# Nine weight-block subtractions move from VectorE to GpSimd in a fused linear-attention and two-MLP kernel

## The chip, the cores and the metric

The kernel runs on one core of a Trainium2 chip. The metric is the device time of one execution in microseconds, the median of several runs. A core has five engines that run their own instruction streams and meet at semaphores: TensorE (PE in the profile; its weight loads are PEld), VectorE (DVE), ScalarE (ACT), GpSimd (POOL) and SyncE (SP), which issues the DMAs here. SBUF is the on-chip memory, PSUM the memory that TensorE writes its results to.

## What is computed

```python
def _attn_ref(q, k, v, f_logit):          # B, H, S, D = 4, 8, 768, 48
    f = 1.0 / (1.0 + np.exp(-f_logit))
    for t in range(S):
        state = f[:, :, t, :, None] * state + np.einsum('bhd,bhe->bhde', k[:, :, t], v[:, :, t])
        y[:, :, t] = np.einsum('bhd,bhde->bhe', q[:, :, t], state)

def _moe_ref(x, w_gate, w_val, w_out, rms_g):     # 3072 tokens, 384 -> 1536 -> 384
    xn = x / np.sqrt(np.mean(x * x, axis=-1, keepdims=True) + 1e-06) * rms_g
    g = xn @ w_gate
    return g * (1.0 / (1.0 + np.exp(-g))) * (xn @ w_val) @ w_out

def _moe2_ref(x, w_in, w_out):                    # 384 -> 2048 -> 384
    h = x @ w_in
    g = np.where(h >= 1, h, np.where(h <= -1, 0.0, (h + 1) ** 2 / 4))
    return g @ w_out
```

The output of the attention, laid out as 3072 rows of 384, goes through the first MLP and then through the second.

## The kernel before

**Tiles.** The 3072 tokens are 24 chunks of 128 (the attention's unit) and 8 tiles of three chunks (384 tokens, the gated MLP's unit). The attention of tile 0 runs first, by itself, up to about 32 us. Then, for each tile, the gated MLP of that tile runs with the attention of the following tile woven in between its blocks; from about 500 us on the second MLP runs by itself, on tiles of 512 tokens.

**Matrix products in two parts.** Products are made from rounded values: a number x is kept as a high part (x rounded to fp32r) and a low part, the rest x - high. A product of w and x is then three: high x high, low x high and high x low. ScalarE makes the high parts (a copy into `high`), VectorE the rests (a subtraction into `low`).

**Weight blocks.** The gated MLP runs over JB = 12 blocks of 128 hidden columns; a block of weights (gate, value and output parts) is 128 x 1152 fp32. Blocks are loaded once, by SyncE's `load_wb(j)`, into one of five places in `staging` (the name in the profile is x_all); a load from block 5 on waits until the rest of the block five before it is made (`w_lo_ready`, j - 4). ScalarE's `split_wb(j)` (L760) makes the high part, VectorE's `split_wb(j)` (L1112, the instruction is L1115) the rest. High and low parts stay in SBUF for all eight tiles, so this is done once, before and during the MLP of tile 0: VectorE makes the rest of block 0 ahead of the MLP, those of blocks 1 and 2 in its first step (j = 0), and that of block j + 2 behind `use_value(0, j)` in steps j = 1 to 9. TensorE's `gate(i, j)` waits for `w_lo_ready` at j + 1.

**A step of the gated MLP.** TensorE: `gate(i, j)`, `value(i, j)` (nine matmuls of 384 columns each, L540), `project_out(i, j - 1)` (nine, L562 and L566), with pieces of the following tile's attention between. ScalarE: a sigmoid of the gate (L770), the high part of h (L775). VectorE: `use_gate` (L1123, gate times sigmoid), `use_value` (L1129, times value), `rest_h` (L1134). TensorE starts the gate of block j + 1 only when `use_gate(i, j)` has freed the bank.

**The second tile's attention.** While tile 0 is in the MLP, the three chunks 3, 4 and 5 are made by `second_tile`, a table of slots (three slots a step; one chunk every nine slots), each engine with its own. For chunk n on VectorE: `decay_after` (four scans, L903), `decay_k` (L937 and L940), `decay_upto` (L915, L918, L920, four scans L925), `decay_q` (L944, which completes `qd`), `decay_state` (L967), `mask_scores` (L975), `update_state` (L982), `normalise` (L988), `rest_x` (L1013). Of these, L903, L915, L925, L937, L940, L944 and L967 read two tensors in SBUF, and so do `rest_h` and `split_wb`; the others read one in PSUM. TensorE's scores (L422) of a chunk wait for `qd` and `kd`.

**GpSimd.** After setting constants, it has one loop over the 24 chunks: wait for the sum of squares of a chunk (`ssq_ready`, from ScalarE, L700), add eps (L389), raise to the power -1/2 (L392). `normalise` waits for the result. Of the second tile, the roots are those of chunks 3, 4 and 5.

Each engine runs its list strictly in the order of the code.

Of the kernel before, what the change touches and what calls it, by code (L numbers as in the profile page):

```python
# [17 lines left out]
F32 = mybir.dt.float32  # L18
F32R = mybir.dt.float32r
ALU = mybir.AluOpType  # L20
# [15 lines left out]
CT = 3  # L36
# [6 lines left out]
NCH = NT * CT  # L43
KM = DM // P
JB, JC = FB // P, FC // P
WB = 3 * DM
# [5 lines left out]
CARRIED = 2 * CT  # L52
# [5 lines left out]
STAGES = NT - CT  # L58
# [3 lines left out]
AHEAD = 3  # L62
# [6 lines left out]
def build(nc, qkf, v, v_rows, rms_g, wb, wc, out, y_rows, kd_dram, x_dram):  # L69
    ctx = ExitStack()  # L70
    with ctx:
# [6 lines left out]
        def sem(name):  # L78
            return ctx.enter_context(nc.semaphore(name))
# [4 lines left out]
        w_hi, w_lo = (x[:, 0:NW] for x in (high, low))  # L84
# [12 lines left out]
        staging = x2_all[:, :, :].rearrange("p k t -> p (k t)")  # L97
# [58 lines left out]
        w_hi_ready = sem("w_hi_ready")  # L156
        w_lo_ready = sem("w_lo_ready")
# [71 lines left out]
        def wc_due(j):  # L229


            first, last = max(j - 2, 0) * WB // WC, max(j - 1, 0) * WB // WC
            return range(first, JC if j == JB else last)
# [3 lines left out]
        with nc.Block() as block:  # L237
# [135 lines left out]
            @block.gpsimd  # L373
            def _(pool):
                nc.gpsimd.memset(minus_half[:, :], -0.5).then_inc(consts_ready, 1)
                nc.gpsimd.memset(eps_col[:, :], EPS).then_inc(consts_ready, 1)
                nc.gpsimd.memset(causal[:, :], 1.0).then_inc(consts_ready, 1)
                nc.gpsimd.memset(ident[:, :], 0.0).then_inc(consts_ready, 1)
                pool.wait_ge(consts_ready, 4)
                nc.gpsimd.affine_select(out=ident[:, :], in_=ident[:, :], compare_op=ALU.not_equal, fill=1.0,  # L380
                                        base=0, pattern=[[-1, P]], channel_multiplier=1).then_inc(consts_ready, 1)
                seen = causal[:, :].rearrange("s (j t) -> s j t", t=HP)
                for h, parts in enumerate((seen[0:HP, 0::2, :], seen[HP:P, 0:2, :])):
                    pool.wait_ge(consts_ready, 5 + h)
                    nc.gpsimd.affine_select(out=parts, in_=parts, compare_op=ALU.is_ge, fill=0.0, base=0,
                                            pattern=[[0, 2], [1, HP]], channel_multiplier=-1).then_inc(consts_ready, 1)
                with pool.Fori(0, NCH) as n:
                    pool.wait_ge(ssq_ready, n + 1)
                    nc.gpsimd.tensor_tensor(mean[:, :], ssq[:, :], eps_col[:, :], ALU.add)\  # L389
                        .then_inc(mean_ready, 1)  # L390
                    pool.wait_ge(mean_ready, n + 1)
                    nc.gpsimd.tensor_tensor(rstd[:, :], mean[:, :], minus_half[:, :], ALU.pow)\  # L392
                        .then_inc(rstd_ready, 1)


            @block.tensor
# [496 lines left out]
            def _(dve):  # L893
# [98 lines left out]
                def find_least():  # L992
                    dve.wait_ge(least_ready, NCH + 1)
                    nc.vector.tensor_reduce(least[:, NP:NP + 1], least[:, 0:NP], AX_X, ALU.min)\
                        .then_inc(least_ready, 1)

                def check_least():

                    dve.wait_ge(least_turned, 1)
                    nc.vector.tensor_reduce(general[:, 0:1], ta[0:1, 0:P], AX_X, ALU.min).then_inc(least_ready, 1)  # L1000
                    dve.wait_ge(least_ready, NCH + 3)
                    nc.vector.tensor_scalar(flag, general[:, 0:1], SMALLEST, None, ALU.is_lt).then_inc(flag_ready, 1)
# [109 lines left out]
                def split_wb(j):  # L1112
                    s = CT + j % STAGES
                    dve.wait_ge(w_hi_ready, j + 1)
                    nc.vector.tensor_tensor(w_lo[:, j * WB:(j + 1) * WB],  # L1115
                                            staging[:, s * WB:(s + 1) * WB],
                                            w_hi[:, j * WB:(j + 1) * WB].bitcast(F32), ALU.subtract)\
                        .then_inc(w_lo_ready, 1)

                def use_gate(i, j):  # L1120

                    dve.wait_ge(sig_ready, i * JB + j + 1)
                    nc.vector.tensor_tensor(h_buf[:, j % 2, :], gate_ps[:, 0:N], act_buf[:, :], ALU.mult)\  # L1123
                        .then_inc(gate_used, 1)

                def use_value(i, j):
                    dve.wait_ge(gate_used, i * JB + j + 2)
                    dve.wait_ge(val_made, i * JB + j + 1)
                    nc.vector.tensor_tensor(h_buf[:, j % 2, :], val_ps[:, 0:N], h_buf[:, j % 2, :], ALU.mult)\  # L1129
                        .then_inc(h_ready, 1)  # L1130

                def rest_h(i, j):
                    dve.wait_ge(h_hi_ready, i * JB + j + 1)
                    nc.vector.tensor_tensor(h_lo[:, j % 2, :], h_buf[:, j % 2, :],  # L1134
                                            h_hi[:, j % 2, :].bitcast(F32), ALU.subtract).then_inc(h_lo_ready, 1)
# [6 lines left out]
                def gated_mlp(i, following, split=False, attention=attention):  # L1142
                    for j in range(JB):
                        if following is not None:
                            attention(following, 3 * j)
                        if j > 0:
                            rest_h(i, j - 1)
                        if j == 0:
                            if split:
                                split_wb(REST_LATE[0])  # L1150
                            use_gate(i, j)
                        if following is not None:
                            attention(following, 3 * j + 1)
                        if j > 0:
                            use_gate(i, j)
                        if following is None and j == 0:
                            find_least()
                        use_value(i, j)
                        if split and j == 0:
                            split_wb(REST_LATE[1])  # L1160
                        if split and 0 < j <= JB - AHEAD:
                            split_wb(j + AHEAD - 1)
                        if following is not None:
                            attention(following, 3 * j + 2)
                        elif j == 0:
                            check_least()
                        elif j == 1:
                            split_x2(0)
                        else:
                            for jc in wc_due(j):  # L1170
                                split_wc(jc)
                    rest_h(i, JB - 1)
                    if following is None:
                        for jc in wc_due(JB):
                            split_wc(jc)

                def split_wc(j):
                    dve.wait_ge(wc_hi_ready, j + 1)
                    nc.vector.tensor_tensor(w_lo[:, j * WC:(j + 1) * WC], wc_stages[j % len(wc_stages)],
                                            w_hi[:, j * WC:(j + 1) * WC].bitcast(F32), ALU.subtract)\  # L1180
                        .then_inc(wc_lo_ready, 1)

                def split_x2(i):
                    dve.wait_ge(x2_hi_ready, i + 1)
                    nc.vector.tensor_tensor(x2_lo[:, (i + 1) % 2, :, :], x2_wide[:, i, :, :], x2_hi[:, (i + 1) % 2, :, :].bitcast(F32),
                                            ALU.subtract).then_inc(x2_lo_ready, 1)
# [56 lines left out]
                normalise(2)  # L1243
                rest_x(0, 2, val_ps)
                gated_mlp(0, 1, split=True, attention=second_tile)
                with dve.Fori(1, NT - 1) as i:
                    gated_mlp(i, i + 1)
                gated_mlp(NT - 1, None)
                dve.wait_ge(wc_lo_ready, JC)
                with dve.Fori(0, NT2 - 1) as i:  # L1250
# [322 lines left out]
```

## Time and profile before

| | |
|---|---|
| median of 3 runs | 945.03 us |
| lowest, highest | 944.8, 945.62 us |
| profiled execution | 945.48 us |
| its span, first to last instruction | 943.7 us |
| TensorE busy | 931.7 us (99%) |
| VectorE busy | 575.7 us (61%) |
| ScalarE busy | 333.1 us (35%) |
| GpSimd busy | 20.7 us (2%) |
| mean granted TensorE clock | 0.999 of full speed |

A row of a timeline gives the start and the duration in us, the engine, the line of the code, the operation, output <- inputs, the shapes, the number of instructions merged and, in brackets, how long the engine had been idle and what it waited for. Instructions of one engine overlap a little, since one is read in while the one before is written out. A row of waits gives what waited, for what, and then the total, the number and the longest in us.

### The profile page before, as it was taken

Reading aid. Unit: us, or ns where it says so; the run is one execution under the profiler, and the core shown is the slowest. Engines: PE = TensorE matmul, PEld = TensorE weight load, DVE = VectorE, ACT = ScalarE, POOL = GpSimd, SP = SyncE. Lnnn points to the kernel's source line nnn. Section 1 sums busy time; section 2 is a strip of 40 time slices with the busy share of each in tenths; the row PEclk is TensorE's granted clock in tenths of the full one; section 3 lists DMA queues with packets and bytes.
Section 4 is the critical chain, followed back from the end, with each engine's and each line's share of the span. In section 5 each row is a group of like instructions: output and inputs, shape, how many; then the busy total and the mean of one; then the engine's idle time right before and its main releaser. Section 6 shows DMA issues by size and latency. Waiting matters only on the chain.

```text
span 943.7 us, 20083 instructions
## 1 busy us (share of the span) xinstructions
PE 931.7 (99%) x7909; PEld 848.9 (90%) x7909; DVE 575.7 (61%) x1126; ACT 333.1 (35%) x586; POOL 20.7 (2%) x59
## 2 busy tenths in 40 slices
PE   7999999999999999999999999999999999999998
PEld 6899999999999999999999988888888888888886
DVE  7788676666757657766666655545455445555453
ACT  3454232333223223233324444333333333333433
POOL 1000000000000000000000000000000000000000
PEclk9999999999999999999999999999999999999999
DMA  6642332242222323322332300000000000000000
GB/s 236 213 148 69 100 112 91 80 122 89 88 90 89 115 80 108 109 83 94 122 99 69 118 1 1 0 33 0 0 33 0 33 0 0 33 0 0 34 1 34
DMA packets 50274, 64.39 MB, mean 68 GB/s; under 512 B 13888, under 2 KB 41152, under 8 KB 50240
## 3 DMA queue, kind: packets, MB, share of 16 engines
q1 hardware_dynamic: 50096, 63.79, 21.1%
q8 instruction: 24, 0.39, 0.2%
q10 hardware_dynamic: 144, 0.13, 0.0%
q14 instruction: 10, 0.08, 0.0%
HBM read 50.92 MB, written 12.98 MB: 68 GB/s over the span
## 4 chain that ended last, share of the span: by engine, by line
PE 96%; DVE 2%; DMA 1%; issue 1%; ACT 1%; POOL 0%; DVEq 0%; POOLq 0%
PE gate_ps L540 16%; PE val_ps L540 16%; PE acc L616 13%; PE val_ps L604 10%; PE gate_ps L604 10%; PE acc L562 10%; PE acc L620 7%; PE acc L566 5%; PE pair_ps L422 2%; PE y_ps L455 2%; PE y_ps L471 2%; PE pair_ps L460 1%; DMA raw<-qkf_dram 1%; PE acc L513 1%; DVE after L903 1%
## 5 line engine op out<-in xcount | busy, mean ns | idle before, releaser
L831 ACT ACTIVATE raw<-raw,columns 128x512 f32<-128x512 f32 x96 | 69.3, 722 | 155.3 <-DVE raw L1193 155.3
L616 PE MATMUL acc<-high,low 128*128 128x512 f32 x282 | 109.8, 389 | 0.0
L616 PE MATMUL acc<-high 128*128 128x512 f32 x282 | 109.7, 389 | 0.0
L562 PE MATMUL acc<-high,low 128*128 128x384 f32 x288 | 96.2, 334 | 0.0
L562 PE MATMUL acc<-high 128*128 128x384 f32 x288 | 96.2, 334 | 0.0
L775 ACT ACTIVATE high<-h_buf 128x384 fp32r<-128x384 f32 x96 | 50.4, 525 | 129.5 <-DVE h_buf L1129 129.5
L770 ACT ACTIVATE act_buf<-gate_ps 128x384 f32<-128x384 f32 x96 | 47.2, 491 | 133.1 <-PE gate_ps L540 133.1
L838 ACT ACTIVATE high<-qd 128x512 fp32r<-128x512 f32 x96 | 60.7, 632 | 73.1 <-DVE qd L1198 73.1
L1193 DVE TENSOR_SCALAR raw<-val_ps 128x512 f32<-128x512 f32 x48 | 33.2, 691 | 77.0 <-PE val_ps L604 77.0
L620 PE MATMUL acc<-low,high 128*128 128x512 f32 x282 | 79.2, 389 | 0.0
L1129 DVE TENSOR_TENSOR h_buf<-val_ps,h_buf 128x384 f32<-128x384 f32 x96 | 53.5, 558 | 31.1 <-PE val_ps L540 29.8
L1193 DVE TENSOR_SCALAR raw<-gate_ps 128x512 f32<-128x512 f32 x48 | 33.1, 689 | 61.9 <-PE gate_ps L604 61.7
L1139 DVE TENSOR_TENSOR low<-qd,high 128x512 fp32r<-128x512 f32 x96 | 65.7, 684 | 5.7 <-ACT high L838 5.1
L540 PE MATMUL gate_ps<-high 128*128 (+1 forms) x288 | 67.7, 342 | 0.5 <-DVE h_buf L1123 0.5
L1123 DVE TENSOR_TENSOR h_buf<-gate_ps,act_buf 128x384 f32<-128x384 f32 x96 | 52.4, 546 | 25.5 <-ACT act_buf L770 24.9
L540 PE MATMUL val_ps<-high 128*128 (+1 forms) x288 | 67.1, 340 | 0.0
L540 PE MATMUL gate_ps<-low,high 128*128 (+1 forms) x288 | 65.4, 334 | 0.0
L540 PE MATMUL gate_ps<-high,low 128*128 (+1 forms) x288 | 65.4, 334 | 0.0
L566 PE MATMUL acc<-low,high 128*128 128x384 f32 x288 | 65.4, 334 | 0.0
L540 PE MATMUL val_ps<-high,low 128*128 (+1 forms) x288 | 65.4, 334 | 0.0
L540 PE MATMUL val_ps<-low,high 128*128 (+1 forms) x288 | 65.4, 334 | 0.0
L616 PEld LDWEIGHTS acc<-high 128*128 128x128 f32 x282 | 52.9, 188 | 11.2
(129 smaller groups left out, 1812.5 us busy)
## 6 DMA issues: line engine op xcount, KB each, us to landing
raw<-qkf_dram SPq DMA_DIRECT2D x22, 768.0 KB, 4.5
x_all<-wb_dram SPq DMA_DIRECT2D x12, 576.0 KB, 4.7
v_sb<-v_dram SPq DMA_DIRECT2D x24, 192.0 KB, 2.4
v_early<-v_dram SPq DMA_DIRECT2D x24, 192.0 KB, 2.5
kd_turn_dram<-after SPq DMA_DIRECT2D x18, 256.0 KB, 2.9
kd<-kd_turn_dram SPq DMA_DIRECT2D x72, 64.0 KB, 2.0
out_dram<-x_all SPq DMA_DIRECT2D x5, 768.0 KB, 3.8
x_turn_dram<-x_all SPq DMA_DIRECT2D x18, 192.0 KB, 1.9
```

The source lines that it names most:

```text
L540: mm = pe.matmul(bank[:, 0:N], wb_part(w, j, part, k), x[:, par, k, :], start=(k == 0 and x is x_hi and w is w_hi), stop=(k == KM - 1 and ...
L562: pe.matmul(acc[:, m, 0:N], wb_part(w, j, 2, m), h_hi[:, j % 2, :], start=(j == 0 and w is w_hi), stop=False)
L566: mm = pe.matmul(acc[:, m, 0:N], wb_part(w_hi, j, 2, m), h_lo[:, j % 2, :], start=False, stop=(j == JB - 1))
L604: mm = pe.matmul(t[:, 0:N2], wc_part(w, j, 0, k), x[:, (i + 1) % 2, k, :], start=(k == 0 and x is x2_hi and w is w_hi), stop=(k == KM - 1 ...
L616: pe.matmul(acc[:, m, 0:N2], wc_part(w, j, 1, m), h2_hi[:, j % 2, :], start=(j == 0 and w is w_hi), stop=False)
L620: mm = pe.matmul(acc[:, m, 0:N2], wc_part(w_hi, j, 1, m), h2_lo[:, j % 2, :], start=False, stop=(j == JC - 1))
L831: nc.scalar.activation(act2_buf[:, j % 2, :], act2_buf[:, j % 2, :], ACT.Square, bias=half_col[:, :], scale=0.5).then_inc(square_ready, 1)
L838: nc.scalar.activation(h2_hi[:, j % 2, :], h2_buf[:, j % 2, :], ACT.Copy)\
L1123: nc.vector.tensor_tensor(h_buf[:, j % 2, :], gate_ps[:, 0:N], act_buf[:, :], ALU.mult)\
L1129: nc.vector.tensor_tensor(h_buf[:, j % 2, :], val_ps[:, 0:N], h_buf[:, j % 2, :], ALU.mult)\
L1139: nc.vector.tensor_tensor(h2_lo[:, j % 2, :], h2_buf[:, j % 2, :], h2_hi[:, j % 2, :].bitcast(F32), ALU.subtract).then_inc(g_lo_ready, 1)
L1193: nc.vector.tensor_scalar(act2_buf[:, j % 2, :], t[:, 0:N2], 1.0, -1.0, ALU.min, ALU.max)\
```

## The change

GpSimd gets a `split_wb` of its own: it waits for the rest of the block before (`w_lo_ready` at j) and for the high part of its block (`w_hi_ready` at j + 1), subtracts, and raises `w_lo_ready`. Its program is now: the roots of chunks 0 to 2; the rests of blocks 3, 4 and 5; the root of chunk 3; blocks 6, 7 and 8; the root of chunk 4; blocks 9, 10 and 11; the root of chunk 5; then the loop over chunks 6 to 23. VectorE keeps blocks 0 to 2, and its nine calls for blocks 3 to 11 go. What ScalarE, TensorE and SyncE run is the same.

```diff
-                with pool.Fori(0, NCH) as n:
+
+                def root(n):
                     pool.wait_ge(ssq_ready, n + 1)
                     nc.gpsimd.tensor_tensor(mean[:, :], ssq[:, :], eps_col[:, :], ALU.add)\
                         .then_inc(mean_ready, 1)
                     pool.wait_ge(mean_ready, n + 1)
                     nc.gpsimd.tensor_tensor(rstd[:, :], mean[:, :], minus_half[:, :], ALU.pow)\
                         .then_inc(rstd_ready, 1)
+
+                def split_wb(j):
+                    s = CT + j % STAGES
+                    pool.wait_ge(w_lo_ready, j)
+                    pool.wait_ge(w_hi_ready, j + 1)
+                    nc.gpsimd.tensor_tensor(w_lo[:, j * WB:(j + 1) * WB],
+                                            staging[:, s * WB:(s + 1) * WB],
+                                            w_hi[:, j * WB:(j + 1) * WB].bitcast(F32), ALU.subtract)\
+                        .then_inc(w_lo_ready, 1)
+
+                for n in range(CT):
+                    root(n)
+                for c in range(CT):
+                    for j in range(AHEAD + c * CT, AHEAD + (c + 1) * CT):
+                        split_wb(j)
+                    root(CT + c)
+                with pool.Fori(CARRIED, NCH) as n:
+                    root(n)
...
@@ -1158,8 +1177,6 @@
                         use_value(i, j)
                         if split and j == 0:
                             split_wb(REST_LATE[1])
-                        if split and 0 < j <= JB - AHEAD:
-                            split_wb(j + AHEAD - 1)
```

In the new file the lines of VectorE up to this place have numbers higher by 19 (L944 is L963), and those behind it by 17.

On GpSimd, from the end of the constants to the loop, the program was this (`columns` holds the sums, means and roots):

```order
L387 UNCONDITIONAL_BRANCH
L387 ISA
L389 ISA
L389 TENSOR_TENSOR columns<-columns 128x1
L392 TENSOR_TENSOR columns<-columns 128x1
```

and it is now, from the root of chunk 2 on (`low` is the rests, `x_all` the staged weights, `high` the high parts):

```order
L390 TENSOR_TENSOR columns<-columns 128x1
L393 TENSOR_TENSOR columns<-columns 128x1
L400 TENSOR_TENSOR low<-x_all,high 128x1152 x3
L390 TENSOR_TENSOR columns<-columns 128x1
L393 TENSOR_TENSOR columns<-columns 128x1
L400 TENSOR_TENSOR low<-x_all,high 128x1152 x3
```

Each root of the second tile has three subtractions ahead of it.

On VectorE, from the last subtraction that stays (block 2) to the `decay_q` of chunk 3, the program was:

```order
L1115 TENSOR_TENSOR low<-x_all,high 128x1152
L903 SCALAR_TENSOR_TENSOR after<-raw 128x127 x4
L1134 TENSOR_TENSOR low<-h_buf,high 128x384
L937 TENSOR_TENSOR kd<-raw,after 128x2x128
L940 TENSOR_TENSOR kd<-raw,after 128x2x2x64
L1123 TENSOR_TENSOR h_buf<-gate_ps,act_buf 128x384
L1129 TENSOR_TENSOR h_buf<-val_ps,h_buf 128x384
L1115 TENSOR_TENSOR low<-x_all,high 128x1152
L915 TENSOR_TENSOR whole<-raw,after 128x4
```

and it is now:

```order
L1134 TENSOR_TENSOR low<-x_all,high 128x1152
L922 SCALAR_TENSOR_TENSOR after<-raw 128x127 x4
L1153 TENSOR_TENSOR low<-h_buf,high 128x384
L956 TENSOR_TENSOR kd<-raw,after 128x2x128
L959 TENSOR_TENSOR kd<-raw,after 128x2x2x64
L1142 TENSOR_TENSOR h_buf<-gate_ps,act_buf 128x384
L1148 TENSOR_TENSOR h_buf<-val_ps,h_buf 128x384
L934 TENSOR_TENSOR whole<-raw,after 128x4
```

The subtraction behind `use_value` (that of block 3) is gone; nothing ahead of `use_gate(0, 1)` has moved.

## Rows read from the trace of the kernel before

**Rows 1.** The page: busy us of each engine, and the clock in 40 slices.
```profile
PE 931.7 (99%) x7909; PEld 848.9 (90%) x7909; DVE 575.7 (61%) x1126; ACT 333.1 (35%) x586; POOL 20.7 (2%) x59
...
PEclk9999999999999999999999999999999999999999
```

**Rows 2.** Stretch, busy us of PE, PEld, DVE, ACT, POOL, clock, DMA, GB/s.
```profile
32.00:102.00 70.00, 69.77 (x787) 67.10 (x787) 59.16 (x121) 31.65 (x57) 2.24 (x6) 1.00 0.38 125
```

**Rows 3.** TensorE's waits from 32 to 102 us, all of them.
```profile
PE gate_ps L540 <- DVE h_buf L1123: 0.2, 1, 0.2
```

**Rows 4.** VectorE's groups writing `low`: ns min/median/max, first and last start.
```profile
L1115 DVE TENSOR_TENSOR low<-x_all,high x12: 1346/1348/1360, 28.1 to 86.4; 128x1152 fp32r<-128x1152 f32 x12
```

**Rows 5.** Timeline of GpSimd: constants, then adds of the root.
```profile
0.81 0.10 POOL L375 MEMSET columns<- 128x1 f32 x1 [0.29 <-POOLq L1563]
...
0.88 0.26 POOL L377 MEMSET causal<- 128x192 f32 x1
...
1.51 0.29 POOL L380 TENSOR_SCALAR_AFFINE_SELECT ident<-ident 128x128 f32<-128x128 f32 x1 [0.24 <-POOL ident L378]
...
14.57 0.82 POOL L389 TENSOR_TENSOR columns<-columns 128x1 f32<-128x1 f32 x1 [12.05 <-ACT xs L700]
...
28.72 0.80 POOL L389 TENSOR_TENSOR columns<-columns 128x1 f32<-128x1 f32 x1 [5.95 <-ACT xs L700]
...
74.10 0.19 POOL L389 TENSOR_TENSOR columns<-columns 128x1 f32<-128x1 f32 x1 [17.10 <-ACT xs L700]
```

**Rows 6.** GpSimd's groups of instructions: busy us, mean ns, idle before.
```profile
L389 POOL TENSOR_TENSOR columns<-columns 128x1 f32<-128x1 f32 x24 | 5.8, 242 | 453.9 <-ACT xs L700 453.9
```

**Rows 7.** Timeline of VectorE beside the adds at 14.57 and 28.72.
```profile
14.99 1.36 DVE L903 TENSOR_TENSOR_SCAN after<-x_all 128x127 f32<-128x127 f32 x4
...
28.12 1.35 DVE L1115 TENSOR_TENSOR low<-x_all,high 128x1152 fp32r<-128x1152 f32 x1
```

**Rows 8.** Timeline of VectorE while tile 0 is in the MLP.
```profile
38.51 0.53 DVE L1134 TENSOR_TENSOR low<-h_buf,high 128x384 fp32r<-128x384 f32 x1
38.96 0.42 DVE L937 TENSOR_TENSOR kd<-raw,after 128x256 f32<-128x256 f32 x1
...
39.63 0.55 DVE L1123 TENSOR_TENSOR h_buf<-gate_ps,act_buf 128x384 f32<-128x384 f32 x1
...
52.49 1.35 DVE L903 TENSOR_TENSOR_SCAN after<-raw 128x127 f32<-128x127 f32 x4
...
59.04 0.15 DVE L915 TENSOR_TENSOR whole<-raw,after 128x4 f32<-128x4 f32 x1
...
61.96 0.68 DVE L944 TENSOR_TENSOR qd<-raw,qd 128x512 f32<-128x512 f32 x1
...
79.88 0.68 DVE L944 TENSOR_TENSOR qd<-raw,qd 128x512 f32<-128x512 f32 x1
```

**Rows 9.** Timeline of ScalarE: rounding of blocks 3, 5, 6, 7, 8 and 10.
```profile
37.40 1.16 ACT L763 ACTIVATE high<-x_all 128x1152 fp32r<-128x1152 f32 x1
...
50.03 1.15 ACT L763 ACTIVATE high<-x_all 128x1152 fp32r<-128x1152 f32 x1
...
55.99 1.17 ACT L763 ACTIVATE high<-x_all 128x1152 fp32r<-128x1152 f32 x1
...
61.08 1.16 ACT L763 ACTIVATE high<-x_all 128x1152 fp32r<-128x1152 f32 x1
...
68.72 1.15 ACT L763 ACTIVATE high<-x_all 128x1152 fp32r<-128x1152 f32 x1
...
79.00 1.16 ACT L763 ACTIVATE high<-x_all 128x1152 fp32r<-128x1152 f32 x1
```

**Rows 10.** Timeline of TensorE: gate of block 2, scores of chunks 4, 5.
```profile
40.33 0.76 PE L540 MATMUL gate_ps<-high 128*128 128x384 f32 x3 [0.23 <-DVE h_buf L1123]
...
63.61 0.95 PE L422 MATMUL pair_ps<-qd,kd 64*64 64x128 f32 x32
...
81.53 0.95 PE L422 MATMUL pair_ps<-qd,kd 64*64 64x128 f32 x32
```

## The prediction

> **What bounds the kernel now.** I read the page's busy times and slices, the busy times and TensorE's waits of the stretch that the edit touches, and then the timelines of the engines there. TensorE is busy for 931.7 of the span's 943.7 us, VectorE for 575.7 and GpSimd for 20.7, at full clock in every slice [rows 1]. The edit acts only while the first tile goes through the gated MLP with the second tile's attention woven in, some 32 to 102 us. There TensorE is busy for 69.77 of 70.00 us and VectorE for 59.16 [rows 2], and TensorE waits once, 0.23 us for `use_gate(0, 1)` [rows 3]. So the stretch is TensorE's, with VectorE close behind.
>
> How close is what matters. `use_gate(0, 1)` (L1123) starts at 39.63 and TensorE takes up the gate of block 2 at 40.33, late by those 0.2 us: no slack at all [rows 8, 10]. The second tile's `decay_q` (L944) ends at 61.96 + 0.68 = 62.64 and the scores that read it start at 63.61; a period of 17.9 us later it is 80.56 against 81.53 [rows 8, 10]. Slack: 1.0 us each time.
>
> **What is removed.** Nine VectorE subtractions of 128x1152, 1346 to 1360 ns each [rows 4]: 9 x 1.35 = 12.1 us of VectorE. Nothing of it is on TensorE's path. TensorE waits once, and ahead of that `use_gate` stands the subtraction of block 2, which stays on VectorE. So the removal is worth nothing of the time, and 0.2 us at the very most; what hides it is TensorE's own row of matmuls. VectorE gets 1.35 us more slack behind each later block.
>
> **What is added on GpSimd.** Nine subtractions of 128x1152 with both inputs in SBUF. No row shows one, so I bound its length, D. A memset takes 0.10 us for one element per partition and 0.26 for 192, so 0.84 ns an element; an affine_select, with one input, takes 0.29 for 128; the root's add, with two, takes 0.19 for one element [rows 5]. Lower end: both inputs at once at the memset's rate, 0.19 + 1151 x 0.84 ns = 1.2 us. One input after the other: if the affine_select's fixed part is 0.19, an input element costs 0.79 ns and D is 0.19 + 1151 x 1.58 ns = 2.0 us; if it is 0.10, the element costs 1.50 and the second input 0.84 more, and D is 0.19 + 1151 x 2.34 ns = 2.9 us, the upper end. With one input the fixed part should be nearer to the memset's, so I take a value toward the upper end: D = 2.6 us. The Trainium skill (GPSIMD Engine Reference, Performance versus the Vector engine) gives 4497 ns for a two-input fp32 operation of 2048 elements; scaled to 1152 elements, an estimate from that page is 2.5 us, which no run shows yet.
>
> **Is it in time?** The tightest place is block 8: ScalarE has rounded it at 68.72 + 1.15 = 69.87 [rows 9], and the root of chunk 4, which stands behind it on GpSimd, is called for at 74.10 [rows 5]. Even D = 4.2 us fits. The other two roots have more room. SyncE's loads of blocks 8 to 11 now wait for GpSimd's rests of blocks 3 to 6, up to D - 1.35 = 1.3 us later than for VectorE's. That of block 10 waits for the rest of block 5, rounded at 50.03 + 1.15 = 51.18 and so done at 53.8, and ScalarE wants block 10 at 79.00 [rows 9]: 25 us of cover for one load. All three queues cost nothing.
>
> **What the two engines do to each other.** This decides. Of the 24 adds, two take 0.82 and 0.80 us where the others take 0.19, as at 74.10 (24 in all are 5.8 us: 22 x 0.19 + 1.62) [rows 5, 6]. Those two begin while VectorE runs operations with both inputs in SBUF: the add at 28.72 ends at 29.52, with the weight subtraction that ran from 28.12 to 29.47; the one at 14.57 ends at 15.39, in the second of the four scans from 14.99 [rows 5, 7]. So a GpSimd read waits until such a VectorE operation is through. The other direction, VectorE waiting for a long GpSimd read, is in no row, since the adds read one element. Its bounds are nothing, and the rest of D each time VectorE comes to such an operation. The Trainium skill (SBUF — State Buffer, Who interferes with whom) calls the shared ports an exclusive lock, kept for a whole instruction by whoever starts first, and counts VectorE operations with two SBUF inputs against GpSimd operations that read SBUF. The trace bears out half of that rule; by its other half this change has a price, without it none.
>
> I take the block to be mutual, since one direction is seen, and walk through the nine blocks in the times of the old trace. A GpSimd subtraction starts when ScalarE's rounding ends.
> - Block 3: rounded at 37.40 + 1.16 = 38.56 [rows 9], in the middle of `rest_h(0)` (38.51). GpSimd gets in behind it; `decay_k` (L937, both inputs in SBUF) would start at 38.96 and waits for D, and `use_gate(0, 1)` stands behind it [rows 8]. Without slack the stall is D: **2.6 us**.
> - Block 4: VectorE is 1.35 us ahead by then, meets it outside its tight chain and falls back to its old place. Nothing.
> - Block 5: holds the scans of `decay_after` (52.49) from 51.18 to 53.8; they were 1.35 us ahead, end 0.7 late at most, and no TensorE work reads them soon [rows 8, 9]. Nothing. Blocks 8 and 11 are like it.
> - Block 6: rounded at 55.99 + 1.17 = 57.16, GpSimd holds to 59.8, and L915 moves from 59.04 to 59.8. It heads a chain without gaps, so L944 moves from 61.96 to 62.72. Block 7 is rounded at 61.08 + 1.16 = 62.24, so GpSimd is in first, L944 runs from 62.24 + 2.6 = 64.84 to 65.52, and with 0.1 us for the signal the scores start at 65.62 in place of 63.61: **2.0 us** [rows 8 to 10].
> - Blocks 9 and 10: the same a period on. L944 moves from 79.88 to 80.6, block 10 is in at 79.00 + 1.16 = 80.16, L944 ends at 80.16 + 2.6 + 0.68 = 83.44, and the scores start at 83.54 in place of 81.53: **2.0 us** [rows 8 to 10].
>
> Sum: 2.6 + 2.0 + 2.0 = **6.6 us**. Later tiles hide none of it, since TensorE is the bound to the end. The profiled execution took 945.48 us, 1.8 more than its span and 0.45 more than the median of the three runs, 945.03. The sum gives 952.1 for a profiled execution (span 950.3) and 951.6 for the median.
>
> **The rivals.**
> - *VectorE isn't held up*, or only for moments. It has 12 us less to do, TensorE had not waited for it, and the time stays at 945.0, or 0.5 more. For it: the lock is seen in one direction alone. Against it: ports that make GpSimd wait for VectorE should make VectorE wait for GpSimd. The edit then does what it says and nothing comes of it; not slower.
> - *One stall only.* If D is under 2.2 us, L944, at 60.1 + D, is in before block 7's rounding ends at 62.24, and only block 3 costs: D of 1.2 to 2.2, so 946.2 to 947.2.
> - *VectorE keeps the ports through a row of its own operations.* GpSimd comes in behind L940, as `use_gate(0, 1)` goes, and only the later two stalls stay: 949.0. For it: at 14.57 the add stayed out past the start of a further scan.
> - *Ports shared piece by piece.* Operations that overlap stretch; `decay_k`, from 38.96 to 39.63, might double, and TensorE loses 0.7: 945.7.
> - *Faster by over 0.2%.* That is 1.9 us; the edit can win back no more than the 0.2 of rows 3. I see no mechanism and leave it a remainder.
>
> **How the numbers follow.** 0.2%, 1.9 us, is about what a measurement of this kernel can tell from no change. Mutual block with three stalls 0.42: 951.6, and 950.7 to 952.5 for D of 2.3 to 2.9, up to 953.5 with a short stall more. Two stalls 0.08; one stall 0.12, half of it under 0.2%; shared ports 0.08; no block 0.27; faster 0.03. Slower 0.42 + 0.08 + 0.06 = 0.56, same 0.27 + 0.08 + 0.06 = 0.41, faster 0.03. To leave out no more than 0.2, the range has to reach down to the unblocked case: 944.7 to 953.5. The likeliest case's own range is 950.7 to 953.5.
>
> **What would show it.** GpSimd's L400 at 2.6 us each. On VectorE a `decay_k` of chunk 3 that starts or ends 2.6 us late, with TensorE waiting 2.6 to 2.9 us for `use_gate(0, 1)`; two waits of 2.0 us for `qd` ahead of the scores of chunks 4 and 5. Were VectorE's two-input operations beside L400 as short as before, and TensorE busy for the whole stretch, the step on the mutual block is wrong. Were L400 over 4.2 us, the roots would be late, which I take for covered. TensorE's clock should stay at full speed.

## The result

| | before | after |
|---|---|---|
| median | 945.15 us (4 runs) | 954.42 us (4 runs, 952.61 to 955.74) |
| profiled execution | 945.48 us | 952.61 us |
| its span | 943.7 us | 950.9 us |
| TensorE busy | 931.7 us | 934.3 us |
| VectorE busy | 575.7 us | 580.1 us |
| GpSimd busy | 20.7 us | 44.8 us |
| mean granted TensorE clock | 0.999 | 0.998 (0.996 in the three others) |

After over before is 1.0095, 95% interval 1.008 to 1.011: slower by 9 us, where 6.6 was forecast. VectorE, rid of nine subtractions (12.1 us), is busy for longer than before.

The waits of TensorE in the kernel after, from 32 to 102 us, answer to [rows 3] (total us, times, longest):

```profile
PE pair_ps L441 <- DVE qd L963: 4.0, 2, 2.0
PE gate_ps L559 <- DVE h_buf L1142: 2.7, 1, 2.7
```

The one wait of 0.2 us has become 2.7, and two waits of 2.0 us on `qd` are new. The timelines of GpSimd, VectorE and TensorE at the first of them, beside [rows 8] and [rows 10]:

```profile
37.66 2.83 POOL L400 TENSOR_TENSOR low<-x_all,high 128x1152 fp32r<-128x1152 f32 x1 [8.58 <-ACT high L782]
```
```profile
37.46 0.53 DVE L1153 TENSOR_TENSOR low<-h_buf,high 128x384 fp32r<-128x384 f32 x1
37.91 2.86 DVE L956 TENSOR_TENSOR kd<-raw,after 128x256 f32<-128x256 f32 x1
40.69 0.41 DVE L959 TENSOR_TENSOR kd<-raw,after 128x256 f32<-128x256 f32 x1
41.03 0.54 DVE L1142 TENSOR_TENSOR h_buf<-gate_ps,act_buf 128x384 f32<-128x384 f32 x1
```
```profile
41.72 0.77 PE L559 MATMUL gate_ps<-high 128*128 128x384 f32 x3 [2.67 <-DVE h_buf L1142]
```

GpSimd's subtraction of block 3 is called for 0.2 us into `rest_h`, gets in behind it and is done at 40.49. The first half of `decay_k` (L956, before L937), 0.42 us long before, takes 2.86: it ends at 40.77, 0.28 behind GpSimd's operation. `use_gate(0, 1)` follows, and TensorE behind it. Note where a block shows itself: as a long duration of the held instruction, not as idle time ahead of it. That is why VectorE's busy time rose.

The second place, blocks 6 and 7, in the same two engines' timelines:

```profile
60.27 2.67 POOL L400 TENSOR_TENSOR low<-x_all,high 128x1152 fp32r<-128x1152 f32 x1 [0.29 <-ACT high L782]
65.35 2.63 POOL L400 TENSOR_TENSOR low<-x_all,high 128x1152 fp32r<-128x1152 f32 x1 [2.41 <-ACT high L782]
```
```profile
60.21 0.61 DVE L1007 SCALAR_TENSOR_TENSOR xs<-y_ps,columns,g_rows 128x384 f32<-128x384 f32 x1
60.74 2.22 DVE L934 TENSOR_TENSOR whole<-raw,after 128x4 f32<-128x4 f32 x1
...
65.26 0.55 DVE L1032 TENSOR_TENSOR low<-pair_ps,high 128x384 fp32r<-128x384 f32 x1
65.73 2.80 DVE L963 TENSOR_TENSOR qd<-raw,qd 128x512 f32<-128x512 f32 x1
```
```profile
68.67 0.95 PE L441 MATMUL pair_ps<-qd,kd 64*64 64x128 f32 x32 [2.02 <-DVE qd L963]
```

Block 6 holds L934, an operation on four columns, for 2.2 us; the chain behind it is late, block 7 gets in ahead of `decay_q` (L963), and the scores start 2.02 us late. The two operations with an input in PSUM, L1007 and L1032, run beside GpSimd's and keep their length. The third place is the same at 88.69.

The part that the sum had not is in the clock. Stretches of the kernel after; the columns are those of [rows 2]:

```profile
42.00:43.50 1.50, 1.50 (x9) 1.50 (x8) 1.43 (x7) 0.53 (x1) 0.00 (x0) 0.87 0.80 320
43.50:46.50 3.00, 3.00 (x12) 2.91 (x12) 2.19 (x5) 2.14 (x3) 0.00 (x1) 0.50 0.18 46
46.50:50.00 3.50, 3.50 (x48) 3.12 (x47) 2.48 (x3) 1.10 (x3) 2.66 (x1) 1.00 0.51 202
```

Behind the gap of 2.67 us, 1.4 us after TensorE has taken up its work again, its clock falls to the lower of its two levels, 1.2 in place of 2.4 GHz, for 3.4 us, while TensorE is fully busy; a group of three matmuls there takes 1.16 us in place of 0.68, and 1.6 us go. The Trainium skill (TensorE: Matmul & The Clock Gate, The HAM clock gate) tells of a gate that follows how busy the array has been. This case shows the fall behind a gap, with the numbers above.

Laid side by side by the start of the same matmuls, the two profiled executions differ so: the gated MLP begins at 30.96 after and 32.03 before, -1.07 us, which is scatter of the start (`use_gate(0, 1)` starts at 38.50 in one and at 40.59 in another profile of kernels that do the same up to there); gate of block 2, +2.46; gate of block 3, +1.58 (the clock); scores of chunk 4, +2.09; scores of chunk 5, +2.10; from there to the end nothing. The sum is +7.16, and 952.61 - 945.48 = 7.13.

### The profile page after: what moved, and what is told of

The parts are those of the page before. It is cut to its first block, busy times and chain, and to the rows that moved or that the text cites. A ratio compares the mean times of both kernels' runs of the same rounds, so it can differ in the third digit from the quotient of the medians.

```text
span 950.9 us, 20026 instructions
## 1 busy us (share of the span) xinstructions
PE 934.3 (98%) x7909; PEld 851.3 (90%) x7909; DVE 580.1 (61%) x1117; ACT 332.8 (35%) x586; POOL 44.8 (5%) x68
## 4 chain that ended last, share of the span: by engine, by line
PE 94%; DVE 4%; DMA 1%; issue 1%; ACT 0%; POOL 0%; DVEq 0%
PE gate_ps L559 16%; PE val_ps L559 15%; PE acc L635 13%; PE gate_ps L623 10%; PE val_ps L623 10%; PE acc L581 10%; PE acc L639 7%; PE acc L585 5%; PE pair_ps L441 2%; PE y_ps L474 2%; PE y_ps L490 2%; PE pair_ps L479 1%; DMA raw<-qkf_dram 1%; DVE qd L963 1%; DVE qd L944 1%
## 5 line engine op out<-in xcount | busy, mean ns | idle before, releaser
L1153 DVE TENSOR_TENSOR low<-h_buf,high 128x384 fp32r<-128x384 f32 x96 | 53.7, 559 | 16.3 <-ACT high L794 16.3
```

## The experiments

The theory: a GpSimd operation that reads SBUF and a VectorE operation with two inputs in SBUF exclude each other for a whole instruction (the lock); the price falls at three meetings, and the clock adds its own. The rivals: each long GpSimd operation costs alike, wherever it stands; any long GpSimd operation does it, reading or not; the clock's fall is no cost of its own. Each run is compared with the kernel before on the same chip, whose medians were 945.4 to 945.6 throughout. Brackets behind a time hold the lowest and highest execution, those behind a ratio its 95% interval.

**The kernel after, again.** No edit.

> The changed kernel unaltered. Theory: three stalls of TensorE by the port lock (2.5 + 2.1 + 2.1 us) and a clock at its lower level for some us after the first of them; how long it stays low differs between executions, so the time scatters from 952.6 to 955.8 with a mean granted clock of 0.998 to 0.996, while the stalls keep their length. Rival: the stalls themselves vary, the clock has no part: then spans would differ at one and the same clock.

Measured: 954.44 us (953.18 to 957.23), ratio 1.0103 (1.0082 to 1.0123). The waits are again 2.7 and twice 2.0 us. The four executions have, in order of their span, 951.5 us at a mean clock of 0.998, 952.4 and 953.1 at 0.996, 955.5 at 0.994. One fall of 3.4 us takes 0.0018 off the mean. Read so, these are one, two and three falls, and in most executions the clock falls more than once; only the profiled execution, with one, shows where. The clock can fall without these gaps too: of 70 executions of the kernel before that were run beside the experiments, one has a mean of 0.998, at 947.14 us. With all eight runs of this kernel the median is 954.4.

**Filled gaps, too much and fitted.** The second uses 9 and 7 in place of 18 and 14.

```diff
                         elif o == 7:
+                            if c > 0:
+                                fill_y(14)
                             score_alone(n, c)
...
+                def fill_y(count):
+                    for _ in range(count):
+                        pe.matmul(y_ps[:, 0:P], ident[:, :], causal[:, 0:P], start=True, stop=True)
...
                         if j > 0:
+                            if attention is second_tile and j == 2:
+                                fill_y(18)
                             gate(i, j)
```

> The changed kernel with matmuls on a free PSUM bank in the three gaps: 18 ahead of the gate of block 2, 14 ahead of the scores of chunks 4 and 5. Clock theory: the stalls stay (6.7 us together), the clock stays at 2.4 GHz throughout, 951.9 us with a scatter under 1 us. Rival, only stalls matter: the time is that of the changed kernel, 953 to 955; if the filling delayed the work behind it, more.

> As the run with matmuls in the gaps, but with half of them (9 and 7), since each takes two passes of 0.117 us: 2.1 and 1.6 us, inside the gaps of 2.7 and 2.0. Clock theory: the three stalls stay, the clock stays up in every run: 951.9 us, scatter about 1 us, that of the kernel before. Rival, the clock's fall is no cost of its own: 954.4 as the changed kernel.

Measured, the first: 955.25 us (954.54 to 956.23), clock 0.999 to 1.0 in all four. The count was wrong: a call shows as two matmuls of 0.12 us each, so 18 calls took 4.2 us in a gap of 2.7, and 14 took 3.3 in 2.0. The fill itself cost 1.1 at each place, which gives back what the clock had saved; behind the first gap the next step takes its old time again, where the kernel after lost 1.6. The three steps together start 9.8 us late against the kernel before, and 945.6 + 9.8 is 955.4: with the clock up, nothing is lost beyond the gaps.

Measured, the second: 951.0 us (950.77 to 952.95), clock 0.999 to 1.0 in all four, 3.4 below the kernel after; ratio 1.0071 (1.0055 to 1.0086). As the clock theory has it, but the profiled execution holds a surprise. The first meeting went the other way there:

```profile
38.36 3.51 POOL L400 TENSOR_TENSOR low<-x_all,high 128x1152 fp32r<-128x1152 f32 x1 [8.58 <-ACT high L790]
```
```profile
38.16 0.54 DVE L1161 TENSOR_TENSOR low<-h_buf,high 128x384 fp32r<-128x384 f32 x1
38.61 0.42 DVE L964 TENSOR_TENSOR kd<-raw,after 128x256 f32<-128x256 f32 x1
38.94 0.42 DVE L967 TENSOR_TENSOR kd<-raw,after 128x256 f32<-128x256 f32 x1
...
40.34 1.54 DVE L942 TENSOR_TENSOR whole<-raw,after 128x4 f32<-128x4 f32 x1
```

GpSimd's request comes 0.20 us into `rest_h`, as in the kernel after, yet VectorE does all three operations first and GpSimd's takes 3.51 us, the wait included. TensorE then lost only what the fill took. So the two at block 3 are in a race, and both of the prediction's outcomes occur. The drop of 3.4 us is therefore made of the clock and, in some executions, of this. The race's part is small, since the fill takes its time whoever wins: the gate of block 2 came 0.9 us earlier than in the profile of the kernel after, measured from the matmuls ahead of the gap. That leaves some 2.5 us to the clock.

**Block 3 back on VectorE.**

```diff
+BACK = (3,)
...
                     for j in range(AHEAD + c * CT, AHEAD + (c + 1) * CT):
-                        split_wb(j)
+                        if j not in BACK:
+                            split_wb(j)
...
                     dve.wait_ge(w_hi_ready, j + 1)
+                    if j > AHEAD:
+                        dve.wait_ge(w_lo_ready, j)
...
+                        if split and j + AHEAD - 1 in BACK:
+                            split_wb(j + AHEAD - 1)
```

A block back on VectorE stands where it stood before; one behind block 3 also waits for GpSimd's rest of the block ahead, so that `w_lo_ready` counts in order.

> Block 3 goes back to VectorE, GpSimd keeps 4 to 11. Lock theory: no wait for the first use_gate, no low clock, two stalls of 2.1 us on qd stay: 949.3 us, clock 0.999. Rival, each GpSimd subtraction costs alike (9.3 us over nine): 8 of them give 953.4.

Measured: 951.12 us (949.95 to 952.8), ratio 1.0064 (1.0047 to 1.008). TensorE's waits from 32 to 102 us:

```profile
PE pair_ps L443 <- DVE qd L965: 4.0, 2, 2.0
PE gate_ps L561 <- DVE h_buf L1146: 0.2, 1, 0.2
```

The first stall is gone and the other two stand. 1.8 above the expectation: the profiled execution, at full clock, took 949.95, the other three, at 0.998, 0.998 and 0.996, took 950.8 to 952.8. By these means the clock falls in some executions where the longest gaps in the stretch are of 2.0 us; no trace shows the place. I had charged the fall to the first gap alone.

**Blocks 7 and 10 back.** The same edit with `BACK = (7, 10)`.

> Blocks 7 and 10 go back to VectorE, GpSimd keeps the other seven. Lock theory: no wait on qd ahead of the scores of chunks 4 and 5; the stall of 2.5 us at block 3 and the low clock behind it (1.6 us or more) stay: 949.2 to 950.3 us, clock 0.998 or less. Rival, each GpSimd subtraction costs alike: seven give 952.3.

Measured: 949.14 us (946.8 to 951.21, six runs), ratio 1.0035 (1.0018 to 1.0051). In the profile the waits on `qd` are gone, that on `use_gate(0, 1)` is 2.7 us, and the clock is at 0.50 behind it. The fall begins here before the gap ends, and the gate of block 2 runs at the lower level from its first matmul. The six executions fall in two groups: three at 0.998 with 949.8 to 951.2, three at full clock with 946.8 to 948.5. The clock alone would give such groups: the stall of 2.5 us without a fall makes 948.0, with one 949.6. The race at block 3, gone VectorE's way, would give about 945.6, and no execution was below 946.8. It may have a part all the same; only the profiled execution has a trace.

**Blocks 3, 7 and 10 back.** `BACK = (3, 7, 10)`.

> Blocks 3, 7 and 10 go back to VectorE, GpSimd keeps six. Lock theory: GpSimd's subtractions still hold VectorE up, but nowhere in the chains that TensorE waits for: 945.2 us, no change against the kernel before. Rival, each GpSimd subtraction costs alike: six give 951.3.

Measured: 945.16 us (944.41 to 946.11, ten runs), ratio 0.9999 (0.9989 to 1.0009). Six long subtractions stay on GpSimd, and VectorE is held as long as before; L936 is the operation on four columns that block 6 meets:

```profile
57.66 2.67 POOL L401 TENSOR_TENSOR low<-x_all,high 128x1152 fp32r<-128x1152 f32 x1 [0.30 <-ACT high L784]
```
```profile
58.13 2.22 DVE L936 TENSOR_TENSOR whole<-raw,after 128x4 f32<-128x4 f32 x1
...
63.12 0.69 DVE L965 TENSOR_TENSOR qd<-raw,qd 128x512 f32<-128x512 f32 x1
```

Nothing waits for it: `decay_q` comes through at its 0.69 us. This ends the rival that each operation costs alike, by which it would have been 951.3.

**Writes only.** GpSimd's subtraction becomes a memset, up to three blocks wide to be as long. This kernel and the two of the next experiment leave the rests of blocks 3 to 11 out.

```diff
-                    nc.gpsimd.tensor_tensor(w_lo[:, j * WB:(j + 1) * WB],
-                                            staging[:, s * WB:(s + 1) * WB],
-                                            w_hi[:, j * WB:(j + 1) * WB].bitcast(F32), ALU.subtract)\
-                        .then_inc(w_lo_ready, 1)
+                    end = min(j + 3, JB)
+                    nc.gpsimd.memset(w_lo[:, j * WB:end * WB].bitcast(F32), 0.0).then_inc(w_lo_ready, 1)
```

> GpSimd's nine operations become memsets to zero of the same rests (up to three blocks wide, 2.9 us each): they write SBUF and read nothing. The rests of blocks 3 to 11 are left out of the result. If it is the read side of the shared ports that blocks VectorE: no VectorE operation is held, 945.2 us. Rival, any GpSimd operation of that length holds VectorE (or its write side does): about 953 as the changed kernel.

Measured: 945.45 us (944.43 to 946.52, ten runs), ratio 0.9997 (0.9987 to 1.0007). GpSimd works as long at the same places, and the operation on four columns that block 6 had held for 2.2 us:

```profile
58.20 2.99 POOL L401 MEMSET low<- 128x3456 f32 x1 [0.28 <-ACT high L780]
```
```profile
58.69 0.15 DVE L932 TENSOR_TENSOR whole<-raw,after 128x4 f32<-128x4 f32 x1
```

At block 3, too, where the subtraction had held `decay_k` for 2.86 us, the memset starts ahead of it and holds nothing:

```profile
39.65 2.99 POOL L401 MEMSET low<- 128x3456 f32 x1 [8.56 <-ACT high L780]
```
```profile
39.92 0.41 DVE L954 TENSOR_TENSOR kd<-raw,after 128x256 f32<-128x256 f32 x1
```

It is GpSimd's reading that blocks. The Trainium skill (SBUF — State Buffer, Who interferes with whom) says that a VectorE instruction with two SBUF inputs contends with a GpSimd instruction that reads SBUF and not with one that only writes it; both halves are in these traces, 2.22 against 0.15 us.

**One input: a multiplication, and a copy.**

```diff
+                    nc.gpsimd.tensor_scalar(w_lo[:, j * WB:(j + 1) * WB],
+                                            staging[:, s * WB:(s + 1) * WB], 0.0, None, ALU.mult)\
+                        .then_inc(w_lo_ready, 1)
```
```diff
+                    nc.gpsimd.tensor_copy(w_lo[:, j * WB:(j + 1) * WB],
+                                          staging[:, s * WB:(s + 1) * WB]).then_inc(w_lo_ready, 1)
```

> GpSimd's nine operations become a multiplication by zero of the staged block: one SBUF input, one output; the rests of blocks 3 to 11 are left out of the result. The first affine_select suggests 1.2 to 1.8 us each. Lock for the whole instruction: VectorE is held that long, one stall of 1.2 to 1.8 at block 3 and none at the scores: 946.4 to 948.5 (more if the clock falls). Rival, the block comes from two inputs taking turns on one port: with one input VectorE gets its turns, 945.2.

> GpSimd's nine operations become plain copies of the staged block (one input; the rests of blocks 3 to 11 are left out of the result, which holds the weights themselves instead). Shorter ones, 1.2 to 1.8 us. By the walk of the prediction, decay_q of chunks 4 and 5 is in before the next block under some 2.2 us: one stall only, the length of one copy, 1.2 to 1.8, with or without a fall of the clock behind it: 946.5 to 949. Rival, three stalls whatever the length: 951 and more.

Measured, the multiplication: 955.15 us (953.2 to 956.02), ratio 1.0099 (1.0082 to 1.0116). I had its length wrong; it takes 3.13 us, more than the two-input subtraction:

```profile
59.86 3.13 POOL L400 TENSOR_SCALAR low<-x_all 128x1152 fp32r<-128x1152 f32 x1 [0.29 <-ACT high L781]
```

One input blocks as two do, which ends the idea of inputs taking turns, and the stalls are longer with it: 2.9 and 2.4 and 2.4 us. The clock did not follow the longest gap. In this profile it stays up behind the first and falls behind the second, where the scores take 1.53 us in place of 0.95:

```profile
42.91 0.76 PE L558 MATMUL gate_ps<-high 128*128 128x384 f32 x3 [2.93 <-DVE h_buf L1141]
...
68.60 1.53 PE L440 MATMUL pair_ps<-qd,kd 64*64 64x128 f32 x32 [2.37 <-DVE qd L962]
```

Measured, the copy: 946.41 us (945.25 to 947.25, ten runs), ratio 1.0014 (1.0004 to 1.0023), 0.1 below the lowest that was expected. A copy takes 1.15 us:

```profile
57.38 1.15 POOL L400 CAST low<-x_all 128x1152 fp32r<-128x1152 f32 x1 [0.28 <-ACT high L780]
```
```profile
57.86 0.68 DVE L932 TENSOR_TENSOR whole<-raw,after 128x4 f32<-128x4 f32 x1
```

It holds L932 too, for 0.5 us, and too briefly to reach `decay_q`. No wait is over 0.2 us from 32 to 102 us; at block 3 the race had gone VectorE's way in the profiled execution. The length of GpSimd's operation decides on the two later stalls, as the walk had it. Whether the remaining 0.9 us is the other outcome of that race in some executions isn't shown.

**Three pieces.**

```diff
+                    for part in range(3):
+                        a, b = j * WB + part * DM, s * WB + part * DM
+                        ins = nc.gpsimd.tensor_tensor(w_lo[:, a:a + DM], staging[:, b:b + DM],
+                                                      w_hi[:, a:a + DM].bitcast(F32), ALU.subtract)
+                    ins.then_inc(w_lo_ready, 1)
```

> Each of GpSimd's nine subtractions is cut in three of 128x384, some 0.9 us each, 2.8 together. Lock by instruction: VectorE gets in between two pieces and each of its operations waits 0.9 us at most; decay_k is two operations and waits at most twice: stall at block 3 about 1.8 us, at the scores (one operation) 0.9 less 0.5 of slack, no low clock: 947 to 948. Rival, GpSimd keeps the ports through a row of its own: as the changed kernel, 953 to 955.

Measured: 949.29 us (948.26 to 951.84), ratio 1.0049 (1.0031 to 1.0066); the profiled execution took 948.26. At block 3 the two engines alternate:

```profile
38.84 3.50 POOL L402 TENSOR_TENSOR low<-x_all,high 128x384 fp32r<-128x384 f32 x3 [8.56 <-ACT high L783]
```
```profile
39.12 1.24 DVE L957 TENSOR_TENSOR kd<-raw,after 128x256 f32<-128x256 f32 x1
40.28 1.21 DVE L960 TENSOR_TENSOR kd<-raw,after 128x256 f32<-128x256 f32 x1
```

Each half of `decay_k` waits for one piece; the stall is 1.9 us and those at the scores 0.4 each. The lock goes by instruction. The median is above the 947 to 948 expected because three of the four executions show the clock at 0.998 or 0.996.

**All nine on GpSimd, three held back.**

```diff
                     pool.wait_ge(w_hi_ready, j + 1)
+                    if j == 3:
+                        pool.wait_ge(gate_used, 3)
+                    if j in (7, 10):
+                        pool.wait_ge(qd_ready, 5 if j == 7 else 6)
```

> All nine subtractions stay on GpSimd, but three start later: block 3 waits until use_gate(0, 1) is done, blocks 7 and 10 until decay_q of chunks 4 and 5 is done. Lock theory, it is the meeting at these three places and not the work on GpSimd: no stall, 945.3 us, no change against the kernel before. Rival, nine long GpSimd operations cost by their number: about 954.

Measured: 948.82 us (947.03 to 949.73, five runs), ratio 1.0042 (1.0028 to 1.0056). The three stalls are gone, and a new one has come:

```profile
PE acc L589 <- DVE low L1157: 2.6, 1, 2.6
```
```profile
39.23 2.66 POOL L404 TENSOR_TENSOR low<-x_all,high 128x1152 fp32r<-128x1152 f32 x1 [10.23 <-DVE h_buf L1146]
43.27 2.63 POOL L404 TENSOR_TENSOR low<-x_all,high 128x1152 fp32r<-128x1152 f32 x1 [1.38 <-ACT high L786]
```
```profile
39.56 2.35 DVE L938 TENSOR_TENSOR whole<-raw,after 128x4 f32<-128x4 f32 x1
...
42.24 3.94 DVE L948 TENSOR_TENSOR_SCAN qd<-raw,inv_whole 128x128 f32<-128x128 f32 x4
46.10 0.53 DVE L1157 TENSOR_TENSOR low<-h_buf,high 128x384 fp32r<-128x384 f32 x1
```

Held back, block 3 holds up the start of `decay_upto` and block 4 its scans, and TensorE waits 2.6 us for `rest_h(1)` ahead of `project_out`. Block 4 by itself costs nothing, as the walk had it: it is called for 4.8 us behind the start of `use_gate(0, 1)` both here and in the next run, where the scans have ended by then; here block 3 has pushed them back by a microsecond, into it. Behind this gap of 2.6 us the clock stays up in the profile; two of the other four executions have a mean of 0.998.

**Eight on GpSimd, two held back.** `BACK = (3,)` together with the waits for blocks 7 and 10.

> Block 3 on VectorE, the other eight on GpSimd, blocks 7 and 10 held back until decay_q of chunks 4 and 5 is done. With nine held back the rest was a meeting of blocks 3 and 4 with the scans of chunk 3 (2.85 us); without block 3 on GpSimd that row can't form. Lock theory: no stall, 945.5 us, no change against the kernel before, with eight long operations on GpSimd. Rival, the number of operations costs: 948 or more.

Measured: 945.31 us (944.44 to 946.75, eleven runs), ratio 0.9996 (0.9987 to 1.0005). TensorE waits 0.2 us from 32 to 102 us, as in the kernel before, with eight subtractions of 2.65 to 3.22 us on GpSimd. Nothing is lost, and nothing is won either.

**The root before the subtraction.** An edit of the kernel before, not of the one after: the same lock read backwards, from [rows 5] and [rows 7].

```diff
-                split_wb(0)
                 normalise(2)
+                split_wb(0)
                 rest_x(0, 2, val_ps)
```

> The kernel before with one exchange on VectorE: the root's user, normalise of chunk 2, ahead of the subtraction of block 0, which made the root's add wait 0.61 us at 28.72. Lock theory: that add takes 0.19 us again and the gated MLP begins 0.6 us earlier: 944.9 against 945.5. Rival: something else is late there (the subtraction itself, or rest_x), and the time stays.

> The kernel before with normalise of chunk 2 ahead of the subtraction of block 0, once more. The first time TensorE's wait for that row fell from 0.9 to 0.3 us and the median by 0.8, inside the interval. Lock theory: 0.6 us less, ratio 0.9994 again. Rival, chance: nothing.

Measured: 944.75 us (eleven runs) against 945.52, ratio 0.9995 (0.9986 to 1.0004), and again 944.92 (eleven runs) against 945.42, ratio 0.9992 (0.9983 to 1.0001). The add at this place takes 0.19 us where it took 0.80, and TensorE's wait for `normalise` goes from 0.9 to 0.3 us. The trace shows the 0.6 us; the times point the same way twice, and each interval still just takes in no change.

## Why the prediction was right and wrong

- **The removal is worth nothing: right.** With eight of nine subtractions taken off VectorE and placed well, the ratio is 0.9996; with all nine replaced by memsets it is 0.9997.
- **D = 2.6 us: right.** GpSimd's subtraction takes 2.63 to 2.67 us undisturbed. The estimate of 2.5 us, scaled from the figure of the Trainium skill (GPSIMD Engine Reference, Performance versus the Vector engine), is 0.1 short.
- **In time, and the queues cost nothing: right.** The root of chunk 4 is called for at 79.17 and the subtraction ahead of it ended at 77.38. None of TensorE's waits in the stretch is for a root or for a block of weights.
- **The block is mutual: right**, and for reads alone. The rivals of no block and of ports shared piece by piece fall.
- **Three stalls of 2.6, 2.0 and 2.0: right**, with 2.5, 2.1 and 2.1 in the profile, at the three places named. Where I took blocks 4, 5, 8 and 11 to cost nothing, they did: with these, 6 and 9 on GpSimd the ratio is 0.9999. One figure of the walk is off: held until 53.8, the scans of `decay_after` would end at 53.8 + 1.35 = 55.15, 1.3 us late and not 0.7. Nothing rests on it.
- **VectorE keeps a row of its operations first**, a rival at 0.08: it is not another case but the other outcome of one and the same race at block 3. It was seen in two profiled executions (the fitted fill and the copies).
- **"TensorE's clock should stay at full speed": wrong**, and this is the step that failed. I wrote it as an aside, from a profile at full clock in every slice, where TensorE's longest wait once the matmuls had begun was 1.2 us. Such slices can't show a fall of 3.4 us: the page after has a 9 in all 40 as well. Gaps of 2 to 2.7 us were new, and I had no row for what comes behind such a gap. One fall costs 1.6 us, as the profile shows, and by the mean clocks there are one to three an execution: 6.6 + 1.6 = 8.2 up to 6.6 + 4.8 = 11.4 us. The eight runs lie 7.5 to 11.7 us above the kernel before, whose start scatters by a microsecond. Filled gaps, with the clock up, took 3.4 us off the median, of which the race at block 3 explains 0.9 at most. The sum was short by this term, and the range, whose upper end of 953.5 held a short stall more but no clock, missed the median of 954.42 by 0.9 us.

## What to carry to other kernels

Work on an idle engine isn't free if it shares a read path with a busy one. Ask, for every long GpSimd operation that reads SBUF, which VectorE operation with two SBUF inputs it can start just ahead of, and whether a chain without slack stands behind that; six or eight of nine cost nothing here, and three at the wrong places cost 9 us with what the clock added. Price a new gap in TensorE's work with what the clock does behind it, above all where the profile before has no gap of that size. And move work off an engine only if something waits for it: VectorE, 85% busy in this stretch, held TensorE up by 0.2 us.

## What was unexpected of the hardware

- A one-input multiplication by a constant on GpSimd takes 3.13 us for 128x1152, longer than the two-input subtraction at 2.65; a copy of the same takes 1.15. The number of inputs doesn't tell the length.
- Who comes first when a GpSimd request arrives 0.2 us into a VectorE operation is not settled by the program: with the same 0.20 us GpSimd got in after one operation in the kernel after and after three in the run with the fitted fill. What decides it stays open.
- A held instruction shows its wait as its own duration on both engines: 2.86 us for one of 0.42 on VectorE, 3.51 for one of 2.65 on GpSimd.
- The length of a gap doesn't settle whether the clock falls behind it. In the traces it fell behind 2.7 us three times and behind 2.4 once, stayed up behind 2.9 and behind 2.6, and was at the lower level for 3.4 us each time. How often it falls differs between executions of one program (mean clock 0.998, 0.996 or 0.994); what decides stays open.
